# Attention scores of a head pair: the two heads in the two partition halves, score tiles by twos

### Which function is being tuned?

```python
scores = scale * np.matmul(q, k.transpose(0, 1, 3, 2))      # 576 x 576 a head, causal
a = np.exp(scores - scores.max(-1, keepdims=True))
a /= a.sum(-1, keepdims=True) + 1e-09
local = np.matmul(a, v)
q_p = phi(q)                                                # elu(q) + 1
mem_out = (q_p @ M_prev) / ((q_p @ z_prev)[..., None] + 1e-06)
x = g * mem_out + (1 - g) * local                           # g = sigmoid(beta), one a head
h = x @ moe_w_in                                            # 512 -> 2048
x = clip-and-square(h) @ moe_w_out                          # 2048 -> 512
h = x @ moe2_w_in
return (np.maximum(h, 0) + alpha * np.minimum(h, 0)) @ moe2_w_out
```

### What does the change do?

The two heads of a pair now lie one below the other: head 0 in partitions 0 to 63 and head 1 in 64 to 127, for q_hi, q_lo, k_hi and k_lo alike. A score tile is made of three passes of 64 rows (hi by hi, lo by hi, hi by lo; lo by lo is dropped). Tiles 0 to 7 are scored by twos, the same queries of both heads, with the passes of the two heads taking turns. The last tile takes three passes of 128 rows, with zeros where a query belongs to the other head. Nothing of q or k is held twice, so the loads, roundings and subtractions handle half as many elements a partition. The loads of q and k have two buffers each. The tile order, the places of the transposed blocks, the `fill` counts and the order of the steps on all engines are changed to suit; a pair still gets 48 fed matmuls. Cut to its core:

```diff
 
-TILES = [(0, 0), (0, 1), (0, 2), (1, 0), (1, 1), (1, 2), (0, 3), (1, 3), (None, 4)]
+
+TILES = [(0, 0), (1, 0), (0, 1), (1, 1), (0, 2), (1, 2), (0, 3), (1, 3), (None, 4)]
 NT = len(TILES)
 KEYS = [S if a is None else P * (t + 1) for a, t in TILES]
 PROB_AT = [sum(QPAD if a is None else P * (t + 1) for a, t in TILES[:i]) for i in range(NT + 1)]
 
-BANK5 = [2, 0, 1, 6, 7, 2, 0, 1]
-BANK3 = [2, 0, 1, 2, 0, 1, 0, 2]
+BANK5 = [0, 1, 2, 6, 7, 0, 1, 2]
+BANK3 = [0, 1, 2, 0, 1, 2, 1, 0]
 TAIL5_AT = 6 * 512 + 224
-TAIL3_AT = 224
+TAIL3_AT = 512 + 224
 HALF_S = S // 2
 
 FREED5 = [-3, -2, -1, 0, 0, 1, 2, 3, 5]
 FREED3 = [-1, 0, 0, 1, 2, 3, 5, 4, 7]
-GROUPS = [(0, 1, 2), (3, 4, 5), (6,), (7,), (8,)]
-NG = len(GROUPS)
-
-
-TURNS = [[(0, 0), (1, 0), (2, 0), (1, 1)], [(2, 1), (2, 2), (3, 0), (4, 0)], [(5, 0), (4, 1), (5, 1), (5, 2)],
+
+TURNS = [[(0, 0), (1, 0), (2, 0), (2, 1)], [(4, 0), (3, 0), (3, 1), (4, 1)], [(4, 2), (5, 0), (5, 1), (5, 2)],
          [(6, j) for j in range(4)], [(7, j) for j in range(4)], [(8, j) for j in range(4)], [(8, 4)]]
+
+PLACED = {(0, 0): (0, 2), (1, 0): (1, 4), (0, 1): (3, 4), (1, 1): (6, 4), (0, 2): (8, 1), (1, 2): (11, 1)}
 TURN_TILE = [max(i for i, _ in blocks) for blocks in TURNS]
...
-            q_raw = sb("q_raw", [P, 2, QPAD])
-            k_raw = sb("k_raw", [P, 2, S])
-            q_hl = [sb(f"q_hl{i}", [P, 2, QPAD], F32R) for i in range(2)]
-            k_hi = [sb(f"k_hi{i}", [P, 2, S], F32R) for i in range(2)]
-            k_lo = [sb(f"k_lo{i}", [P, 2, S], F32R) for i in range(2)]
+            q_raw = [sb(f"q_raw{i}", [P, QPAD]) for i in range(2)]
+            k_raw = [sb(f"k_raw{i}", [P, S]) for i in range(2)]
+            q_hi = [sb(f"q_hi{i}", [P, QPAD], F32R) for i in range(2)]
+            q_lo = [sb(f"q_lo{i}", [P, QPAD], F32R) for i in range(2)]
+            k_hi = [sb(f"k_hi{i}", [P, S], F32R) for i in range(2)]
+            k_lo = [sb(f"k_lo{i}", [P, S], F32R) for i in range(2)]
...
             def attend_sync(sp):
                 def load_k(p):
-                    after(sp, s_klo, 2 * p)
-                    sp.dma_start(k_raw[:], kT_in[p]).then_inc(s_k, 16)
+                    after(sp, s_klo, p - 1)
+                    sp.dma_start(k_raw[p % 2][:], kT_in[p]).then_inc(s_k[p % 2], 16)
 
                 def load_q(p):
-                    after(sp, s_qlo, 2 * p)
-                    sp.dma_start(q_raw[:], qT_in[p]).then_inc(s_q, 16)
+                    after(sp, s_qlo, p - 1)
+                    sp.dma_start(q_raw[p % 2][:], qT_in[p]).then_inc(s_q[p % 2], 16)
...
                 def scale_k(p):
-                    pool.wait_ge(s_khi, p + 2)
-                    pool.tensor_scalar(k_raw[:], k_raw[:], 1.0 / D ** 0.5, 1.0, ALU.mult, ALU.mult).then_inc(s_ks, 1)
+                    pool.wait_ge(s_khi, p + 1)
+                    k = k_raw[p % 2][:]
+                    pool.tensor_scalar(k, k, 1.0 / D ** 0.5, 1.0, ALU.mult, ALU.mult).then_inc(s_ks, 1)
 
                 def rest_of_k(p):
-                    pool.wait_ge(s_ks, p)
+                    if p > 0:
+                        pool.wait_ge(s_ks, p)
+                    else:
+                        pool.wait_ge(s_khi, 1)
                     after(pool, s_score, NT * (p - 1))
-                    for a in range(2):
-                        pool.tensor_tensor(k_lo[p % 2][:, a], k_raw[:, a], k_hi[p % 2][:, a].bitcast(F32),
-                                           ALU.subtract).then_inc(s_klo, 1)
-
-                def rest_of_first_k(a):
-                    pool.wait_ge(s_khi, a + 1)
-                    pool.tensor_tensor(k_lo[0][:, a], k_raw[:, a], k_hi[0][:, a].bitcast(F32), ALU.subtract)\
+                    pool.tensor_tensor(k_lo[p % 2][:], k_raw[p % 2][:], k_hi[p % 2][:].bitcast(F32), ALU.subtract)\
                         .then_inc(s_klo, 1)
 
                 def rest_of_q(p):
-                    pool.wait_ge(s_qhi, p + 2)
-                    pool.wait_ge(s_neg, p + 1)
-                    pool.wait_ge(s_klo, 2 * p + 2)
-                    for a in range(2):
-                        if a:
-                            pool.wait_ge(s_qlo, 2 * p + 1)
-                        pool.tensor_tensor(q_hl[p % 2][D:P, a], q_raw[D:P, a], q_hl[p % 2][D:P, a].bitcast(F32),
-                                           ALU.subtract).then_inc(s_qlo, 1)
+                    pool.wait_ge(s_qhi, p + 1)
+                    pool.tensor_tensor(q_lo[p % 2][:], q_raw[p % 2][:], q_hi[p % 2][:].bitcast(F32), ALU.subtract)\
+                        .then_inc(s_qlo, 1)
...
                 def round_q(p):
-                    act.wait_ge(s_q, 16 * p)
+                    act.wait_ge(s_q[p % 2], 16 * (p // 2 + 1))
                     after(act, s_score, NT * (p - 1))
-                    act.activation(q_hl[p % 2][:], q_raw[:], ACT.Copy).then_inc(s_qhi, 1)
+                    act.activation(q_hi[p % 2][:], q_raw[p % 2][:], ACT.Copy, scale=1.0 if p else 1.0 / D ** 0.5)\
+                        .then_inc(s_qhi, 1)
 
                 def round_k(p):
-                    act.wait_ge(s_k, 16 * p)
+                    act.wait_ge(s_k[p % 2], 16 * (p // 2 + 1))
                     after(act, s_score, NT * (p - 1))
-                    act.activation(k_hi[p % 2][:], k_raw[:], ACT.Copy, scale=1.0 / D ** 0.5).then_inc(s_khi, 1)
+                    act.activation(k_hi[p % 2][:], k_raw[p % 2][:], ACT.Copy, scale=1.0 / D ** 0.5 if p else 1.0)\
+                        .then_inc(s_khi, 1)
...
+                for p in range(PAIRS):
+                    ahead, two_ahead = live(p + 1), live(p + 2)
+                    wide = p + 1 < HP
+                    normalise(p, 4)
+                    lows(p, 6)
+                    normalise(p, 5)
+                    lows(p, 7)
+                    normalise(p, 6)
+                    lows(p, 8)
+                    normalise(p, 7)
+                    if ahead and wide:
+                        lows(p + 1, 0)
+                    normalise(p, 8)
                     if ahead:
+                        make_norm(p + 1)
+                    rest_of_x(p, 0)
+                    if ahead and not wide:
                         lows(p + 1, 0)
                     if ahead:
                         lows(p + 1, 1)
+                        for i in range(2, 5):
                             normalise(p + 1, i - 2)
                             lows(p + 1, i)
+                        normalise(p + 1, 3)
+                    rest_of_x(p, 1)
+                    if ahead:
+                        lows(p + 1, 5)
                     if two_ahead:
                         make_phi(p + 2)
...
-                def scores(p, i):
-                    a, t = TILES[i]
+                def scores(p, g):
                     par = p % 2
-                    if i in (0, 3):
-                        pe.wait_ge(s_qlo, 2 * p + (2 if i else 1))
-                        pe.wait_ge(s_klo, 2 * p + (2 if i else 1))
-                    after(pe, s_scaled, NT * p + (FREED5 if p < HP else FREED3)[i])
-                    if a is None:
+                    if g == 0:
+                        pe.wait_ge(s_qlo, p + 1)
+                        pe.wait_ge(s_klo, p + 1)
+                    passes = ((q_hi, k_hi), (q_lo, k_hi), (q_hi, k_lo))
+                    freed = FREED5 if p < HP else FREED3
+                    if 2 * g == NT - 1:
+                        after(pe, s_scaled, NT * p + freed[NT - 1])
                         at = tail_at(p)
                         for r in range(2):
                             keys = slice(r * HALF_S, r * HALF_S + HALF_S)
-                            for n in range(4):
-                                k = (k_hi, k_lo)[n % 2][par]
-                                pe.matmul(flat[:, at + r * HALF_S:at + r * HALF_S + HALF_S],
-                                          q_hl[par][:, n // 2, MAIN:QPAD], k[:, n // 2, keys],
-                                          start=n == 0, stop=r == 0 and n == 3)
+                            for n, (q, k) in enumerate(passes):
+                                pe.matmul(flat[:, at + r * HALF_S:at + r * HALF_S + HALF_S], q[par][:, MAIN:QPAD],
+                                          k[par][:, keys], start=n == 0, stop=r == 0 and n == 2)
                         pe.matmul(flat[:, at + MAIN:at + S], ident16[:], hide216[:],
                                   start=False, stop=True).then_inc(s_score, 1)
                     else:
-                        for n, k in enumerate((k_hi[par], k_lo[par])):
-                            pe.matmul(score(p, i), q_hl[par][:, a, t * P:t * P + P], k[:, a, 0:KEYS[i]],
-                                      start=n == 0, stop=False)
-                        pe.matmul(psum[:, bank(p, i), t * P:t * P + P], ident16[:], hide16[:],
-                                  start=False, stop=True).then_inc(s_score, 1)
+                        after(pe, s_scaled, NT * p + max(freed[2 * g], freed[2 * g + 1]))
```

(199 more changed lines are left out.)

15 lines of the change are left out of this document (3 added, 12 removed).

### What did one profiled run look like?

How to read it: one execution, slowest core, us unless ns; L and a number is a source line. 1 busy time by engine, 2 the same in 40 slices (tenths; PEclk the granted TensorE clock), 3 DMA queues, 4 the chain that set the end, 5 groups by cost and what they waited for, 6 DMA issues and landing times.

```text
span 1046.5 us, 14515 instructions
## 1 busy us (share of the span) xinstructions
PE 1004.0 (96%) x5328; PEld 818.5 (78%) x5328; DVE 574.6 (55%) x1197; ACT 422.9 (40%) x883; POOL 285.6 (27%) x251
## 2 busy tenths in 40 slices
PE   4778999999999999999899999999999999999998
PEld 3656777777777778988788877888888888888897
DVE  5997666666666600164687776544433443343443
ACT  4776566665656422344556553102111211211121
POOL 6798665444444037000022146200000000000000
PEclk9999999999999999999999999999999999999999
DMA  5435444443441146342444433000100100000010
GB/s 190 157 132 174 138 140 131 136 142 125 148 148 58 51 128 204 127 126 64 149 153 149 131 121 115 17 1 1 41 0 1 41 1 1 33 9 1 1 41 21
DMA packets 49126, 92.71 MB, mean 89 GB/s; under 512 B 5536, under 2 KB 13728, under 8 KB 49056
## 3 DMA queue, kind: packets, MB, share of 16 engines
q1 hardware_dynamic: 49056, 91.78, 27.0%
HBM read 68.17 MB, written 23.59 MB: 88 GB/s over the span
## 4 chain that ended last, share of the span: by engine, by line
PE 76%; DVE 10%; ACT 6%; issue 3%; DMA 3%; POOL 0%; SPq 0%; ACTq 0%; POOLq 0%
PE psum L1050 19%; PE psum L1031 19%; PE psum L173 16%; PE psum L1028 14%; PE psum L724 3%; DMA h_in<-spill 3%; DVE prob L641 2%; PE psum L766 2%; DVE phi L601 2%; ACT psum L466 2%; DVE low L625 2%; ACT q_hl L457 2%; PE psum L714 2%; PE psum L707 2%; PE psum L756 1%
## 5 line engine op out<-in xcount | busy, mean ns | idle before, releaser
L939 ACT ACTIVATE g_hi<-h_in 128x512 fp32r<-128x512 f32 (+1 forms) x160 | 93.7, 585 | 352.0 <-PE psum L1031 271.4
L944 DVE TENSOR_TENSOR g_lo<-h_in,g_hi 128x512 fp32r<-128x512 f32 (+1 forms) x160 | 108.8, 681 | 153.2 <-ACT g_hi L939 153.0
L173 PE MATMUL psum<-x_lo,wa_hi 128*128 128x512 f32 (+1 forms) x320 | 125.9, 393 | 0.0
L173 PE MATMUL psum<-x_hi,wa_hi 128*128 128x512 f32 (+1 forms) x320 | 123.9, 387 | 1.4 <-ACT stage L145 1.4
L1028 PE MATMUL psum<-g_hi,wb_hi 128*128 128x512 f32 (+1 forms) x320 | 119.0, 372 | 4.6 <-DVE g_lo L944 4.2
L173 PE MATMUL psum<-x_hi,wa_lo 128*128 128x512 f32 (+1 forms) x320 | 120.8, 378 | 0.0
L1028 PE MATMUL psum<-g_hi,wb_lo 128*128 128x512 f32 (+1 forms) x320 | 118.2, 369 | 0.0
L1028 PE MATMUL psum<-g_lo,wb_hi 128*128 128x512 f32 (+1 forms) x320 | 118.2, 369 | 0.0
L1050 PE MATMUL psum<-x_hi,wa_lo 128*128 128x512 f32 (+1 forms) x320 | 117.7, 368 | 0.0
L1050 PE MATMUL psum<-x_lo,wa_hi 128*128 128x512 f32 (+1 forms) x320 | 117.7, 368 | 0.0
L1050 PE MATMUL psum<-x_hi,wa_hi 128*128 128x512 f32 (+1 forms) x320 | 117.6, 368 | 0.0
(11 more groups left out here) (99 smaller groups left out, 1867.2 us busy)
## 6 DMA issues: line engine op xcount, KB each, us to landing
spill<-stage SPq DMA_DIRECT2D x64, 256.0 KB, 3.3
h_in<-spill SPq DMA_DIRECT2D x64, 256.0 KB, 2.7
q_raw<-in_qT SPq DMA_DIRECT2D x15, 640.0 KB, 3.9
k_raw<-in_kT SPq DMA_DIRECT2D x15, 576.0 KB, 4.3
w_stage<-in_w_out SPq DMA_DIRECT2D x32, 256.0 KB, 2.7
q_nat<-in_q_nat SPq DMA_DIRECT2D x16, 320.0 KB, 5.3
v_nat<-in_v_nat SPq DMA_DIRECT2D x16, 320.0 KB, 4.8
w_in_stage<-in_w_in SPq DMA_DIRECT2D x16, 256.0 KB, 3.6
```

The lines of the kernel that those rows point to most:

```text
L173: mm = pe.matmul(hid1(n), w[:, f, c * P:c * P + P], x[:, c, at:at + t], start=step == 0, stop=step == STEPS - 1)
L939: act.activation(g_hi[:, n % G_RING, 0:t], h_in[:, n % H_RING, 0:t], ACT.Copy).then_inc(s_ghi, 1)
L944: dve.tensor_tensor(g_lo[:, n % G_RING, 0:t], h_in[:, n % H_RING, 0:t], g_hi[:, n % G_RING, 0:t].bitcast(F32), ALU.subtract).then_inc(s_gl ...
```

### What were the times without the change?

| | |
|---|---|
| time, median of 3 runs | 1046.86 us (1045.33 to 1050.73) |
| time of the profiled execution | 1048.37 us |
| span of the profiled execution | 1046.5 us |
| PE busy | 1004.0 us (96%), 5328 matmuls |
| DVE busy | 574.6 us (55%) |
| ACT busy | 422.9 us (40%) |
| POOL busy | 285.6 us (27%) |
| chain that ended last | PE 76%, DVE 10%, ACT 6%, issue 3%, DMA 3% |

### What did the forecast say?

TensorE was taken to set the time, except in the first four pairs, bound by a chain through VectorE and ScalarE. 1046.9 - 6 (those pairs, start) - 5 (fed pairs) + 2 (waits) = 1038 us, range 1026 to 1050.

### Faster or slower?

Run time went up by 2.3%.

The changed kernel takes 1070.08 us (median of 4 runs, 1068.7 to 1072.23) against 1047.07 us before: ratio 1.0226, 95% interval 1.0203 to 1.0248. It is 23 us slower, outside the predicted range and on the other side.

A forecast was written before the change was run, and what follows sets the result against it.

The forecast's parts named there:

- Tiles by twos wait, and VectorE gets its work in bursts: 2 us: Score tiles on three banks: scoring by twos waits for two tiles to be normalised, VectorE's work is bursty; 2 us charged.
- Pairs 0 to 3 gain 1.2 us each, and the start as much: First four pairs and start: halved q rounding, GpSimd subtractions and first loads shorten the chain; 6 us saved in all.
- To the other side: passes one after the other and half a microsecond of wait, 1058 us: Twelve fed pairs: serial 64-row passes add 0.9 us each, waits half a microsecond; 1058 us; slower by over 0.5%: 0.13.
- Some of phi's slowness should come back: First four pairs: phi takes 1.49 us beside GpSimd; halved subtractions return some, within the 1.2 us a pair.
- The two halves overlap: Score passes of fed pairs: row halves run at the same time, 2.5 us a pair against 3.3 before.
- Weight loads eat half of that gain, 5 us stay: Fed pairs' short tiles: weight loads rise from four to six for two tiles; half of 0.8 us stays, 5 us over twelve.
- the 11 us of gain that the prediction added up: Whole kernel: 6 us saved in the first four pairs and start, plus 5 us in twelve fed pairs.

### Why was the prediction wrong?

**The main cause.** The change rewrote the order of the steps on each engine, and put steps with no hurry ahead of the normalising that TensorE waits for. It is shown: with phi, the second piece of x and the last tile put elsewhere in the order, and everything else of the change kept, the kernel took 1044.14 us instead of 1070.08, and 1045.72 without the change. In the kernel before, phi and the piece of x stood behind the normalising of tile 4; the change put them ahead of it. The same moves were not tried on the kernel before.

**Forecast: Tiles by twos wait, and VectorE gets its work in bursts: 2 us.** This is the step of the prediction that failed first. The wait was foreseen and its price put at 2 us over all twelve fed pairs (4 to 15, between whose steps the first feed-forward layer is put). It was 1.27 us in one fed pair: from 90 to 380 us TensorE waited 16.5 us for the normalising ahead of tiles scored by twos, where it had waited 2.2 us before. The new VectorE order was there to be read: between the scoring of tiles 4 and 5 and the normalising of tile 4, which frees the bank for tile 6, it has a maximum, a piece of x, another maximum and phi. With the lengths that these and the normalising have in the trace (0.57, a wait for ScalarE's rounding, 0.55, 0.73 and 0.86 us) that is some 4 us, where TensorE has 2.8 us of work. The reason given, that scoring by twos as such makes the waits and bursts, is not what cost most: with phi put later in the fed pairs the kernel took 1061.47 us, and with the piece of x put sooner as well 1055.66 us, 14.4 us less than the changed kernel, and of the wait ahead of tiles 6 and 7 some 0.05 us was left.

**Forecast: Pairs 0 to 3 gain 1.2 us each, and the start as much.** This step failed too: up to a mark in pair 0 (ScalarE's rounding of its second piece of x) the kernel lost 1.7 us, and from there to the same mark in pair 3 it lost 9.4 us. The sum took shorter steps off a chain without following the chain in the new order. Phi went onto the loop of these pairs with 1.73 us, the last tile's scores moved behind a group of transposes, and the gate's chain started with a load that landed 6.4 us after its issue. Phi later in these pairs alone gave 1060.24 us, the last tile sooner alone 1064.52 us, the two together 11.5 us on top of the moves in the fed pairs, and beta first, on top of all other moves, 3.6 us.

**Forecast: To the other side: passes one after the other and half a microsecond of wait, 1058 us.** Of this way to a slower kernel the wait came, larger than half a microsecond, and the passes did not run one after the other. That the first pairs would lose was in neither sum.

**Forecast: Some of phi's slowness should come back.** It did where GpSimd was idle at the time and not where it wasn't. In the fed pairs phi fell from 1.70 us to 0.81; in pairs 0 to 3 it took 1.7 us on average and 1.5 before, because the subtraction for q, though halved, still ran right then. The page "SBUF — State Buffer" of the Trainium skill, section "SBUF: two separate sides", says that a VectorE instruction with two SBUF inputs and a GpSimd instruction that reads SBUF exclude each other on a shared pair of ports. This case's trace agrees as to the pairing: 1.81 us beside a GpSimd subtraction, 0.81 us beside an idle GpSimd. Either side can pay: in the kernel before, phi once (at 74.05 us) took 0.81 us beside a GpSimd subtraction, and that subtraction took 1.98 us instead of 1.27.

**Forecast: The two halves overlap.** Right. In the changed kernel's timeline of TensorE, two passes of 512 columns start where one started before ("x2" counts both heads):

```profile
181.43 0.50 PE L711 MATMUL psum<-k_hi,q_hi 64*128 64x512 f32 x2 [1.26 <-DVE prob L628]
181.77 0.39 PE L711 MATMUL psum<-k_hi,q_lo 64*128 64x512 f32 x2
182.00 0.40 PE L711 MATMUL psum<-k_lo,q_hi 64*128 64x512 f32 x2
```

From 181.77 to 182.00 us is 0.23 us for 1,024 columns.

**Forecast: Weight loads eat half of that gain, 5 us stay.** Right that little stays, wrong on the reason and too high on the rest. For tiles of 128 columns two heads' passes start every 0.11 us, and one pass took 0.11 to 0.12 us before, so the loads of the halves overlap too. What costs is the change between passes of 128 and of 64 rows:

```profile
194.31 0.40 PE L173 MATMUL psum<-x_hi,wa_hi 128*128 128x512 f32 x1
194.55 0.40 PE L173 MATMUL psum<-x_lo,wa_hi 128*128 128x512 f32 x1
194.87 0.33 PE L711 MATMUL psum<-k_hi,q_hi 64*128 64x128 f32 x2
195.04 0.27 PE L711 MATMUL psum<-k_hi,q_lo 64*128 64x128 f32 x2
195.15 0.27 PE L711 MATMUL psum<-k_lo,q_hi 64*128 64x128 f32 x2
195.35 0.29 PE L715 MATMUL psum<-hide,ident 128*128 128x128 bf16 x2
```

From the last 128-row pass to the first of 64 rows it is 0.32 us instead of 0.24, and from the last of 64 rows back to the mask 0.20 instead of 0.11. The way back costs about 0.09 us in all four groups. The way in costs as much in the two groups where it can be compared cleanly (tiles 0 to 3), and 0.16 us ahead of tiles 6 and 7 (with phi and x moved), where a wait may be in it; tiles 4 and 5 follow the value products and have nothing to be compared with. That makes up to 0.7 us a pair, against 0.8 us of columns saved. Summed from start to start, idle time left out, over pairs 4 to 13 of the kernel with phi and x moved, the score passes take 3.56 us a pair instead of 4.28, and the same 48 fed passes 13.18 instead of 12.69; 0.34 of these 0.49 us stand right ahead of passes of 64 rows. The page "TensorEngine Tiling (Array Packing)" of the Trainium skill, section "Key Properties", says that a change of tiling mode drains TensorE; the trace fits that, at about 0.09 us a change here, and does not show the draining itself. The gain was 0.1 us a pair once the waits were gone (23.8 against 23.91 us), not 0.4.

**What stays open.** With phi, x and the last tile moved, the 11 us of gain that the prediction added up did not come: 1044.14 against 1045.72 us is within the noise (ratio 0.9972 to 1.0008), and with beta first as well, as it was before the change, it is 1040.58, 5 us less. Those 5 us lie at the start. From pair 3 to pair 15 this kernel takes 1 to 2 us less than before the change, and from pair 0 to pair 3 still 1.4 to 2 us more, depending on the mark, though every load, rounding and subtraction of q and k is halved. The loop of these pairs then still has phi on it (0.81 us), and phi's norm on VectorE (0.74 us), a product on GpSimd (1.27 us) and transposes, which the change left as they were; the transposes take 1.12 us at the lower clock level there (granted clock 0.91 on average from 40 to 100 us, 0.94 before). Which of these holds it was not tried.

### What carries over to other kernels?

When a change rewrites the order of in-order engines, write down for each buffer that is waited for what now stands ahead of the step that frees it, with lengths from the trace, and compare that with the work that the waiting engine has meanwhile. Work saved off the path paid nothing in pairs 0 to 3 here, and a step without hurry ahead of a releasing one was paid once for every pass of the loop: some 0.7 us for phi in each fed pair. Look also at who else runs at that moment: phi was twice as long beside a GpSimd subtraction (1.81 us) as beside an idle GpSimd (0.81 us).

### What was not expected of the hardware?

A VectorE step with two inputs of 640 elements a partition took 0.81 us with GpSimd idle and up to 1.81 us with GpSimd subtracting. A step with one input of 8 elements a partition took 0.17 us with GpSimd idle and 1.36 us beside a GpSimd product. A change between passes of 128 and of 64 rows cost about 0.09 us each way; by the count above these changes used up nearly all that two halves running at the same time saved for tiles of 128 to 512 columns. And idle time was followed by slower work: in pair 2 TensorE idled 2.72 and then 0.91 us, its granted clock fell to 0.50, the lower of its two levels, and the passes behind that took 0.24 us instead of 0.13.
